# Inverse decays of the chunk beyond in turn 12 of VectorE, their products a turn later on GpSimd, row sums in the next half

## The chip, the cores and the metric

The kernel runs on one core of a Trainium2 chip. What counts is the device time of one execution, in microseconds (us), as the median over runs.

## The reference

A linear attention with decaying state feeds a first MLP, whose result goes to a mixture of eight experts, one expert for each token.

```python
# r, k, v, w: (4, 8, 768, 48), u: (8, 48)
for t in range(S):
    cur = einsum('bhd,bhe->bhde', u[None] * kt, vt)
    y[:, :, t] = einsum('bhd,bhde->bhe', rt, state + cur)
    state = wt[:, :, :, None] * state + einsum('bhd,bhe->bhde', kt, vt)
x = y of all heads, as (3072, 384)
h = x @ w_in                                      # 384 -> 2048
x = (maximum(h, 0) + alpha * minimum(h, 0)) @ w_out
logits = x @ w_gate                               # 8 experts
out = softmax weight of the best expert * (maximum(x @ w1[e], 0) @ w2[e])   # 384 -> 1024 -> 384
```

## The kernel before

The 3072 tokens are four batches of 768. Attention and first MLP go by halves of 384 tokens, eight of them, numbered 0 to 7 (`g` in the code); a half has three chunks (`c`) of 128 tokens. While the first MLP of one half runs, the attention of the next half is computed between its steps. The MLP of a half has 16 turns, 0 to 15 (`f`): turn `f` multiplies one block of 128 hidden features. After the halves, the experts run slot by slot; that part is not touched.

Every value is kept as a high and a low float16 part, so each product is three matmuls, and each evacuation has a part for ScalarE (high) and one for VectorE or GpSimd (low).

**A turn on each engine.** The order on each engine is written out by hand, turn by turn, and engines meet by semaphores.
- TensorE (`body` under `block.tensor`): the hidden product of turn f+3 (L1675 to L1678), a piece of attention, the output product of turn f (L1687 to L1689). The piece is scores of chunk c in turns 0, 4, 8 (L1622); the transpose of the decayed keys in turns 1, 5, 9 (L1613), which waits for the first att_l; attend in turns 2, 6, 10 (L1631 to L1653); the transpose of y in turns 3, 7, 11 (L1607), which waits for VectorE's y rows. Where the next half is odd, its third chunk has no state to update, and so no L1613; L1613 of the third chunk therefore stands in halves 1, 3 and 5 alone.
- ScalarE: `hidden_neg` (L786, the step of the turn), `hidden_high` of the turn before (L793, writes gh), then the turn's own: `decayed_keys` (L719, four scalings of kt) of chunk 1 in turn 1, chunk 2 in turn 5, and of the first chunk of the half after next in turn 13; `rows_out` in turn 2 (L755), which copies the finished rows of the half before out of PSUM and waits until all three scatters of older rows have landed; `unit_high` (L839 and L841), which scales a piece of expert weights that a DMA of SyncE's queue has brought, in turns 0, 4, 6, 8, 9, 10, 12 and 14.
- VectorE: the step of the turn (L1267), which waits for L786; masks (L1088) and the first att_l (L1095) in turns 3, 7, 11; the second att_l, `low_k` in 4, 8, 12; state and `y_rows` (L1134) in 5, 9, 13. Between them stand the decays: `decays` (L1015, four scans) make the products of w along a chunk, `inverses` (L1025 the reciprocal of every second, L1030 the others by a product with w) their inverses; `row_sums` (L1080) add up r*k*u by heads.
- GpSimd: `hidden_low` (L594), which waits for gh of its turn; `decayed_k` (L545, kt = k times the inverses, waits for L1030), `decayed_q` (L549), `row_products` (L556), `row_weights` (L562, what row_sums wait for), `diagonal` (L571), `unit_low` (L588), and in turns 12, 13 and 15 a `scatter` each (L580), which starts an indirect DMA of finished rows.

**Which chunk where.** In half g the first two chunks of half g+2 (in the code `b + 1, half`, chunks 0 and 1) are prepared from turn 8 on: decays of chunk 0 in turn 8, of chunk 1 in turn 12, their inverses in turns 10 and 14, products on GpSimd from turn 11 on. The third chunk of half g+1 (`nb, nh`, chunk 2) gets its decays in turn 0 and inverses in turn 1. The parts of half g+2 exist in halves 0 to 5; half 6 prepares nothing beyond half 7.

**SyncE's queue.** SyncE issues loads in one fixed order (`middle`). Each waits until its buffer is free. `load_tok` waits for `c_copied`, which the row sums raise (L1080); `load_w` for `inv_done`, which the inverses raise (L1030); `load_rk` for `qt_done` (L549). What stands behind a waiting load waits too. So the load of expert weights for turn 12 (`load_hu(j + 3)`) stands behind `load_tok(b, half, 1)`, which waits for the row sums of turn 10; and `load_tok(b, half, 2)` is followed by the next half's `load_w` and `load_rk`.

Of the kernel before, what the change touches and what calls it, by code (L numbers as in the profile page):

```python
# [76 lines left out]
def build(nc, w, rk_in, rk_tok, v, u, w_in, alpha, w_out, w_out_t, w_gate, w_exp, out):  # L77
    ctx = ExitStack()
    with ctx:
# [433 lines left out]
        def _(pool):  # L513
# [44 lines left out]
            def row_weights(b, half, c):  # L558

                m, at = 6 * b + 3 * half + c, (half + c) % 2  # L560
                pool.wait_ge(rk_done, m + 1)
                pool.tensor_tensor(tok[:, at, 1, :], tok[:, at, 0, :], u_rep[:, :], ALU.mult).then_inc(ku_done, 1)  # L562
# [50 lines left out]
            def body(b, first, last):  # L613
                for half in range(2):
                    g = 2 * b + half
                    start, end = first and half == 0, last and half == 1
                    lows, unit = LO_AT_START if start else LO_AT, FIRST_UNIT[g]
                    nb, nh = b + half, 1 - half
                    for f in range(NF):
                        hidden_low(g, f)  # L620
                        if g >= 2 and f == 0:
                            unit_low(unit - 2)
                        if end and f == 1:
                            unit_low(unit - 1)
                        if start:
                            if f == 1:
                                row_products(nb, nh, 0)
                            if f == 2:
                                row_weights(nb, nh, 0)
                            if f == 4:  # L630
                                decayed_k(nb, nh, 1)
                            if f == 5:
                                decayed_q(nb, nh, 1)
                            if f == 8:
                                decayed_k(nb, nh, 2)
                            if f == 9:
                                decayed_q(nb, nh, 2)
                        elif not end:
                            if f == 1:
                                decayed_k(nb, nh, 2)  # L640
                            if f == 2:
                                decayed_q(nb, nh, 2)
                        if g >= 2 and not end and f == 2:
                            unit_low(unit - 1)
                        if not end:
                            if f in (3, 7, 11):
                                diagonal(nb, nh, f // 4)
                            if f in (3, 6):
                                row_products(nb, nh, f // 3)
                            if f in (4, 9):  # L650
                                row_weights(nb, nh, f // 4)
                        if f in lows and not end:
                            unit_low(unit + lows.index(f))
                        if not last:
                            if f == 11:
                                decayed_k(b + 1, half, 0)
                            if f == 12:
                                decayed_q(b + 1, half, 0)
                            if f == 13:
                                row_products(b + 1, half, 0)  # L660
                            if f == 14:
                                row_weights(b + 1, half, 0)
                                decayed_k(b + 1, half, 1)
                            if f == 15:
                                decayed_q(b + 1, half, 1)
                        if not start and not end and f in (12, 13, 15):
                            scatter(g - 1, (12, 13, 15).index(f))
                        if end and f >= 9 and f < 12:
                            scatter(g - 1, f - 9)

            body(0, True, False)
            for b in range(1, B - 1):
                body(b, False, False)
# [320 lines left out]
        def _(dve):  # L994
# [264 lines left out]
            def mlp(b, half, first, last):  # L1259
                g = 2 * b + half  # L1260
                start, end = first and half == 0, last and half == 1
                nb, nh = b + half, 1 - half
                for f in range(NF):
# [6 lines left out]
                    if not end:  # L1270
# [4 lines left out]
                        if start and f == 1:  # L1275
                            w_in_low(0, 1)
                        if not start and f == 1:
                            inverses(nb, nh, 2)
                        if f == 2:
                            v_low(nb, nh, 0)  # L1280
# [32 lines left out]
                    if not last:  # L1313
                        if f == 8:
                            decays(b + 1, half, 0, b_hid[f][:, 0:C])
                        if f == 12:
                            decays(b + 1, half, 1, b_hid[f][:, 0:C])
                    if start and f == 4:
                        w_out_low(0, 1)
# [12 lines left out]
                        dve.tensor_copy(lane[:, :], iota_i[:, 8:9])  # L1332
                        dve.tensor_copy(next_row[:, :], iota_i[:, 16:16 + NE + 1]).then_inc(dve_const, 1)
                    if not last:
                        if f == 10:
                            inverses(b + 1, half, 0)
                        if f == 14:
                            inverses(b + 1, half, 1)
                        if f == 15:
                            row_sums(b + 1, half, 0)  # L1340
                    if start and f == 15:
                        dve.wait_ge(dve_const, 3)
                    if not start and not end:
# [558 lines left out]
```

## Time and profile before

| what | value |
|---|---|
| median of 3 runs | 787.7 us (787.44 to 795.22) |
| the profiled execution | 791.64 us |
| its span | 789.8 us |
| mean granted clock of TensorE | 0.979 of full speed |
| TensorE busy | 737.8 us (93%) |
| VectorE busy | 469.9 us (59%) |
| GpSimd busy | 391.7 us (50%) |
| ScalarE busy | 364.5 us (46%) |

The span is what the profiler's records cover; the execution's own time is 1.8 us longer. Times in the trace count from the start of the span. PE is TensorE, DVE VectorE, ACT ScalarE, POOL GpSimd, SPq SyncE's queue. A bracket at the end of a row of the order in time is how long the engine stood idle before it, and what ended that. `x4` is a row that merges four instructions. L12 is line 12 of the kernel before. Half 2 runs from about 182 to 243 us, half 3 to 305, half 4 to 366, half 6 from 428 to 488.

### The profile page before, as it was taken

To read this page: it belongs to the slowest core of one execution; us is meant where nothing else is said; L and a number is where in the kernel's file an instruction comes from. 1 tells how busy PE (TensorE), PEld (TensorE's weight loads), DVE (VectorE), ACT (ScalarE), POOL (GpSimd) and SP (SyncE) were. 2 spreads that over 40 slices of the span, in tenths; PEclk is the share of its full clock that TensorE was granted. 3 is DMA by queue.
4 is the path that set the end of the run, shared out by engine and by line. 5 is a ranking of instruction groups with operands and counts; after the bars stand their busy time and mean duration, and the time that the engine had idled before them with its cause. 6 is when DMAs were issued, how large, how long until landed. Compare 5 with 4: busy or idle time off the path is not lost.

```text
span 789.8 us, 17773 instructions
## 1 busy us (share of the span) xinstructions
PE 737.8 (93%) x6779; PEld 518.4 (66%) x6779; DVE 469.9 (59%) x959; ACT 364.5 (46%) x734; POOL 391.7 (50%) x372
## 2 busy tenths in 40 slices
PE   4689989989999989999989999997999999999995
PEld 3447655656765666665666666656787878878783
DVE  7995877677768777786786763464433333333331
ACT  3652576647646756646756664462121221212210
POOL 6452567769759759778768875352010101101011
PEclk9987999999999999999999999998999999999998
DMA  8838318372653653645545245797799776776763
GB/s 345 330 131 236 134 62 298 110 250 92 220 213 119 231 211 121 230 140 193 193 151 180 80 160 191 285 419 271 259 394 381 282 246 223 239 263 214 251 232 115
DMA packets 42838, 171.61 MB, mean 217 GB/s; under 512 B 5214, under 2 KB 13152, under 8 KB 37120
## 3 DMA queue, kind: packets, MB, share of 16 engines
q1 hardware_dynamic: 30160, 108.18, 38.8%
q10 hardware_dynamic: 9072, 52.09, 18.7%
q0 software_dynamic: 3520, 10.17, 3.3%
q8 instruction: 58, 0.95, 0.5%
q14 instruction: 28, 0.23, 0.1%
HBM read 133.87 MB, written 37.33 MB: 217 GB/s over the span
## 4 chain that ended last, share of the span: by engine, by line
PE 66%; DMA 8%; DVE 7%; POOL 5%; issue 5%; ACT 3%; SPq 1%; ACTq 1%; POOLq 0%; DVEq 0%
PE bank L1687 5%; PE bank L1689 5%; PE bank L1688 5%; PE bank L1675 5%; PE bank L1676 5%; PE bank L1678 5%; PE bank L1833 4%; PE bank L1831 4%; PE bank L1832 4%; PE bank L1796 4%; PE bank L1797 4%; PE bank L1798 4%; DMA arena<-w_exp_dram 4%; PE bank L1647 2%; DMA route_rows<-xrow,pos 2%
## 5 line engine op out<-in xcount | busy, mean ns | idle before, releaser
L594 POOL TENSOR_TENSOR act_buf<-act_buf 128x384 f16<-128x384 f32 x128 | 119.6, 934 | 148.7 <-ACT act_buf L793 147.8
L1267 DVE SCALAR_TENSOR_TENSOR act_buf<-neg,slope,bank 128x384 f32<-128x384 f32 x128 | 77.8, 608 | 89.4 <-ACT neg L786 88.9
L1687 PE MATMUL bank<-arena,act_buf 128*128 128x392 f16 x384 | 128.2, 334 | 1.5 <-POOL act_buf L594 1.0
L682 POOL DMA_INDIRECT out_dram<-neg,dest x28 | 27.6, 984 | 203.0 <-DVE neg L1520 195.4
L1689 PE MATMUL bank<-arena,act_buf 128*128 128x392 f16 x384 | 128.1, 334 | 0.0
L1688 PE MATMUL bank<-arena,act_buf 128*128 128x392 f16 x384 | 128.1, 334 | 0.0
L1675 PE MATMUL bank<-xh,arena 128*128 128x384 f16 x384 | 126.8, 331 | 1.3 <-DVE act_buf L1267 0.6
L1676 PE MATMUL bank<-xl,arena 128*128 128x384 f16 x384 | 126.7, 331 | 0.0
L1796 PE MATMUL bank<-shared,arena 128*128 128x128 f16 x672 | 116.5, 221 | 1.4 <-DMA arena<-expert_split 1.4
L1797 PE MATMUL bank<-shared,arena 128*128 128x128 f16 x672 | 116.5, 221 | 0.0
L1798 PE MATMUL bank<-shared,arena 128*128 128x128 f16 x672 | 116.4, 221 | 0.0
L786 ACT ACTIVATE neg<-bank 128x384 f32<-128x384 f32 x128 | 62.4, 488 | 104.2 <-PE bank L1678 102.1
L588 POOL TENSOR_TENSOR arena<-arena 128x768 f16<-128x768 f32 x52 | 89.8, 1727 | 0.0
L1678 PE MATMUL bank<-xh,arena 128*128 128x384 f16 x384 | 83.6, 327 | 0.0
L1459 DVE SCALAR_TENSOR_TENSOR shared<-bank,shared 128x512 f16<-128x512 f32 x56 | 38.7, 691 | 67.8 <-ACT shared L947 67.7
L1831 PE MATMUL bank<-arena,shared 128*128 (+1 forms) x224 | 73.0, 326 | 0.0
L1832 PE MATMUL bank<-arena,shared 128*128 (+1 forms) x224 | 73.0, 326 | 0.0
L1833 PE MATMUL bank<-arena,shared 128*128 (+1 forms) x224 | 73.0, 326 | 0.0
L947 ACT ACTIVATE shared<-bank 128x512 f16<-128x512 f32 x56 | 33.4, 597 | 85.1 <-PE bank L1798 85.1
L1796 PEld LDWEIGHTS bank<-shared,arena 128*128 128x128 f16 x672 | 66.7, 99 | 2.0 <-DMA arena<-expert_split 2.0
L793 ACT ACTIVATE act_buf<-act_buf 128x384 f16<-128x384 f32 x128 | 66.1, 517 | 1.7 <-DVE act_buf L1267 1.7
L1797 PEld LDWEIGHTS bank<-shared,arena 128*128 128x128 f16 x672 | 66.6, 99 | 0.3
(174 smaller groups left out, 1552.3 us busy)
## 6 DMA issues: line engine op xcount, KB each, us to landing
arena<-expert_split ACTq DMA_DIRECT2D x29, 1536.0 KB, 8.2
arena<-w_exp_dram SPq DMA_DIRECT2D x32, 768.0 KB, 7.5
expert_split<-arena SPq DMA_DIRECT2D x32, 768.0 KB, 5.4
arena<-expert_split SPq DMA_DIRECT2D x9, 1536.0 KB, 10.4
arena<-rk_in_dram SPq DMA_DIRECT2D x24, 512.0 KB, 5.5
arena<-rk_tok_dram SPq DMA_DIRECT2D x24, 384.0 KB, 3.6
arena<-w_dram SPq DMA_DIRECT2D x24, 256.0 KB, 6.4
shared<-route_rows ACTq DMA_DIRECT2D x31, 197.0 KB, 2.7
```

Source lines behind the costliest of these rows:

```text
L594: pool.tensor_tensor(gl[:, f % 4, :], gf[:, f % 4, :], gh[:, f % 4, :], ALU.subtract).then_inc(gl_done, 1)
L1675: pe.matmul(at, wih[:, k, fs], xh[:, half, k, :], start=(k == 0), stop=False)
L1676: pe.matmul(at, wih[:, k, fs], xl[:, half, k, :], start=False, stop=False)
L1678: done = pe.matmul(at, wil[:, k, fs], xh[:, half, k, :], start=False, stop=(k == KD - 1))
L1687: pe.matmul(at, gh[:, f % 4, ts], woh[:, f, :], start=(f == 0), stop=False)
L1688: pe.matmul(at, gh[:, f % 4, ts], wol[:, f, :], start=False, stop=False)
L1689: last = pe.matmul(at, gl[:, f % 4, ts], woh[:, f, :], start=False, stop=(f == NF - 1))
L1796: pe.matmul(at, wh, x2h[:, n % 2, ks], start=(k == 0), stop=False)
L1797: pe.matmul(at, wh, x2l[:, n % 2, ks], start=False, stop=False)
L1798: last = pe.matmul(at, wl, x2h[:, n % 2, ks], start=False, stop=(k == KD - 1))
L1831: pe.matmul(at, hth[:, n % 2, fs], wh, start=(f == 0), stop=False)
L1832: pe.matmul(at, htl[:, n % 2, fs], wh, start=False, stop=False)
```

## The change

The moves, all in halves 0 to 5 unless said otherwise:
- VectorE: the inverses of the first chunk of half g+2 go from the end of turn 10 into turn 12, ahead of the decays of its second chunk.
- GpSimd: `decayed_k` of this chunk goes from turn 11 to 12, `decayed_q` from 12 to 13, `row_products` from 13 to 14, `row_weights` from 14 to 15. `decayed_k` and `decayed_q` of the second chunk stay in turns 14 and 15.
- VectorE: the row sums of this chunk go from turn 15 to turn 1 of the next half, ahead of the inverses of the third chunk. (In halves 1 to 6.)

```diff
--- before.py
+++ after.py
@@ -652,16 +652,15 @@
                         if f in lows and not end:
                             unit_low(unit + lows.index(f))
                         if not last:
-                            if f == 11:
+                            if f == 12:
                                 decayed_k(b + 1, half, 0)
-                            if f == 12:
+                            if f == 13:
                                 decayed_q(b + 1, half, 0)
-                            if f == 13:
+                            if f == 14:
                                 row_products(b + 1, half, 0)
-                            if f == 14:
-                                row_weights(b + 1, half, 0)
                                 decayed_k(b + 1, half, 1)
                             if f == 15:
+                                row_weights(b + 1, half, 0)
                                 decayed_q(b + 1, half, 1)
                         if not start and not end and f in (12, 13, 15):
                             scatter(g - 1, (12, 13, 15).index(f))
@@ -1275,6 +1274,7 @@
                         if start and f == 1:
                             w_in_low(0, 1)
                         if not start and f == 1:
+                            row_sums(nb, nh, 0)
                             inverses(nb, nh, 2)
                         if f == 2:
                             v_low(nb, nh, 0)
@@ -1314,6 +1314,7 @@
                         if f == 8:
                             decays(b + 1, half, 0, b_hid[f][:, 0:C])
                         if f == 12:
+                            inverses(b + 1, half, 0)
                             decays(b + 1, half, 1, b_hid[f][:, 0:C])
                     if start and f == 4:
                         w_out_low(0, 1)
@@ -1332,12 +1333,8 @@
                         dve.tensor_copy(lane[:, :], iota_i[:, 8:9])
                         dve.tensor_copy(next_row[:, :], iota_i[:, 16:16 + NE + 1]).then_inc(dve_const, 1)
                     if not last:
-                        if f == 10:
-                            inverses(b + 1, half, 0)
                         if f == 14:
                             inverses(b + 1, half, 1)
-                        if f == 15:
-                            row_sums(b + 1, half, 0)
                     if start and f == 15:
                         dve.wait_ge(dve_const, 3)
                     if not start and not end:
```

Lines of the changed kernel behind 663 count from one to three less than those of the kernel before (L1025 is L1024, L1267 is L1266).

VectorE from behind the row sums of turn 10 in half 3, before (L1025 and L1030 inverses, L1267 the step of a turn, L1088 masks, L1095 att_l, L1101 low_k, L1015 decays):

```order
L1025 RECIPROCAL arena<-arena 128x256
L1030 TENSOR_TENSOR arena<-arena 128x256
L1197 TENSOR_TENSOR place<-place,oh 128x24
L1267 SCALAR_TENSOR_TENSOR act_buf<-neg,slope,bank 128x384
L1088 TENSOR_TENSOR bank<-bank,earlier 128x512 x2
L1095 SCALAR_TENSOR_TENSOR att_l<-bank,att_h 128x512
L1201 TENSOR_REDUCE posf<-place 128x3
L1207 CAST pos<-posf 128x3
L1267 SCALAR_TENSOR_TENSOR act_buf<-neg,slope,bank 128x384
L1095 SCALAR_TENSOR_TENSOR att_l<-bank,att_h 128x512
L1101 SCALAR_TENSOR_TENSOR ktok_l<-bank,ktok_h 128x512
L1015 SCALAR_TENSOR_TENSOR arena<-arena,bank 128x128 x4
```

The same piece of the changed kernel:

```order
L1196 TENSOR_TENSOR place<-place,oh 128x24
L1266 SCALAR_TENSOR_TENSOR act_buf<-neg,slope,bank 128x384
L1087 TENSOR_TENSOR bank<-bank,earlier 128x512 x2
L1094 SCALAR_TENSOR_TENSOR att_l<-bank,att_h 128x512
L1200 TENSOR_REDUCE posf<-place 128x3
L1206 CAST pos<-posf 128x3
L1266 SCALAR_TENSOR_TENSOR act_buf<-neg,slope,bank 128x384
L1094 SCALAR_TENSOR_TENSOR att_l<-bank,att_h 128x512
L1100 SCALAR_TENSOR_TENSOR ktok_l<-bank,ktok_h 128x512
L1024 RECIPROCAL arena<-arena 128x256
L1029 TENSOR_TENSOR arena<-arena 128x256
L1014 SCALAR_TENSOR_TENSOR arena<-arena,bank 128x128 x4
```

The two instructions of the inverses have gone from between the row sums and turn 11 to between low_k and decays.

VectorE from turn 15 of half 3 to turn 1 of half 4, before (L1080 row sums, L1025 and L1030 the third chunk's inverses):

```order
L1267 SCALAR_TENSOR_TENSOR act_buf<-neg,slope,bank 128x384
L1080 TENSOR_REDUCE c_sb<-arena 128x8
L1267 SCALAR_TENSOR_TENSOR act_buf<-neg,slope,bank 128x384
L1015 SCALAR_TENSOR_TENSOR arena<-arena,bank 128x128 x4
L1267 SCALAR_TENSOR_TENSOR act_buf<-neg,slope,bank 128x384
L1025 RECIPROCAL arena<-arena 128x256
L1030 TENSOR_TENSOR arena<-arena 128x256
L1267 SCALAR_TENSOR_TENSOR act_buf<-neg,slope,bank 128x384
L1036 SCALAR_TENSOR_TENSOR arena<-arena 128x384
```

And now:

```order
L1266 SCALAR_TENSOR_TENSOR act_buf<-neg,slope,bank 128x384 x2
L1014 SCALAR_TENSOR_TENSOR arena<-arena,bank 128x128 x4
L1266 SCALAR_TENSOR_TENSOR act_buf<-neg,slope,bank 128x384
L1079 TENSOR_REDUCE c_sb<-arena 128x8
L1024 RECIPROCAL arena<-arena 128x256
L1029 TENSOR_TENSOR arena<-arena 128x256
L1266 SCALAR_TENSOR_TENSOR act_buf<-neg,slope,bank 128x384
L1035 SCALAR_TENSOR_TENSOR arena<-arena 128x384
```

The row sums have moved behind the decays of the third chunk, into turn 1.

GpSimd from behind its step of turn 12 to its last scatter, in halves 1 to 5, before (L594 the step of a turn, L545 decayed_k, L549 decayed_q, L556 row products, L562 row weights, L580 a scatter):

```order
L549 TENSOR_TENSOR shared<-arena 128x512
L580 DMA route_rows<-xrow,pos 25728x394
L594 TENSOR_TENSOR act_buf<-act_buf 128x384
L556 TENSOR_TENSOR arena<-arena 128x384
L580 DMA route_rows<-xrow,pos 25728x394
L594 TENSOR_TENSOR act_buf<-act_buf 128x384
L562 TENSOR_TENSOR arena<-arena,u_rep 128x384
L545 TENSOR_TENSOR shared<-arena 128x512
L594 TENSOR_TENSOR act_buf<-act_buf 128x384
L549 TENSOR_TENSOR shared<-arena 128x512
L580 DMA route_rows<-xrow,pos 25728x394
```

And now, from the same place:

```order
L545 TENSOR_TENSOR shared<-arena 128x512
L580 DMA route_rows<-xrow,pos 25728x394
L594 TENSOR_TENSOR act_buf<-act_buf 128x384
L549 TENSOR_TENSOR shared<-arena 128x512
L580 DMA route_rows<-xrow,pos 25728x394
L594 TENSOR_TENSOR act_buf<-act_buf 128x384
L556 TENSOR_TENSOR arena<-arena 128x384
L545 TENSOR_TENSOR shared<-arena 128x512
L594 TENSOR_TENSOR act_buf<-act_buf 128x384
L562 TENSOR_TENSOR arena<-arena,u_rep 128x384
L549 TENSOR_TENSOR shared<-arena 128x512
L580 DMA route_rows<-xrow,pos 25728x394
```

One instruction more, L545 of the first chunk, stands between the step of turn 12 and the last scatter; L549, L556 and L562 each stand a turn later.

## Rows read from the trace of the kernel before

**Rows 1.** Who TensorE waited for: us in total, times, longest us.
```profile
PE bank L1613 <- DVE att_l L1095: 11.6, 7, 3.1
```

**Rows 2.** Half 1: stretch, length, busy time of five engines, granted clock, DMA share, GB/s.
```profile
162.00:178.00 16.00, 13.86 (x108) 8.82 (x107) 10.87 (x22) 8.52 (x19) 8.28 (x9) 0.89 0.77 273
```

**Rows 3.** Order of time in half 3: start, us, engine, line, operation [idle before, releaser].
```profile
280.09 0.49 ACT L786 ACTIVATE neg<-bank 128x384 f32<-128x384 f32 x1 [2.67 <-PE bank L1678]
...
283.45 1.74 DVE L1025 RECIPROCAL arena<-arena 128x256 f32<-128x256 f32 x1
...
285.22 0.59 DVE L1030 TENSOR_TENSOR arena<-arena 128x256 f32<-128x256 f32 x1
...
287.28 0.60 DVE L1267 SCALAR_TENSOR_TENSOR act_buf<-neg,slope,bank 128x384 f32<-128x384 f32 x1
...
289.90 0.66 PE L1613 MATMUL bank<-ident,shared 128*128 128x128 f32 x4 [2.14 <-DVE att_l L1095]
...
293.35 0.84 ACT L839 ACTIVATE arena<-arena 128x768 f32<-128x768 f32 x1 [2.16 <-DMA arena<-w_exp_dram]
...
297.18 0.55 DVE L1134 SCALAR_TENSOR_TENSOR ytok<-bank,cv 128x384 f32<-128x384 f32 x1
...
298.52 0.49 PE L1607 MATMUL bank<-ident,ytok 128*128 128x128 f32 x3
```

**Rows 4.** The same for half 6, whose turn 10 holds no inverses.
```profile
466.12 0.49 ACT L786 ACTIVATE neg<-bank 128x384 f32<-128x384 f32 x1 [2.67 <-PE bank L1678]
...
470.54 0.60 DVE L1267 SCALAR_TENSOR_TENSOR act_buf<-neg,slope,bank 128x384 f32<-128x384 f32 x1
...
481.17 0.49 PE L1607 MATMUL bank<-ident,ytok 128*128 128x128 f32 x3
```

**Rows 5.** Chain of work in order of time, half 2: start us, us, what.
```profile
219.70 0.02 ACT neg L786
...
222.59 0.56 DVE c_sb L1080
...
225.23 7.92 DMA arena<-w_exp_dram
...
233.18 0.85 ACT arena L839
...
235.84 0.56 DVE ytok L1134
```

**Rows 6.** Order of time on ScalarE, half 0 turn 9 and half 2 turn 13.
```profile
89.53 0.69 ACT L719 ACTIVATE shared<-shared,arena 128x128 f32<-128x128 f32 x2 [2.67 <-POOL shared L545]
...
235.17 0.51 ACT L793 ACTIVATE act_buf<-act_buf 128x384 f16<-128x384 f32 x1
```

**Rows 7.** Order of time, half 2 turn 12 to half 3 turn 1: GpSimd, ScalarE, TensorE.
```profile
236.63 1.18 POOL L549 TENSOR_TENSOR shared<-arena 128x512 f32<-128x512 f32 x1
...
238.99 0.93 POOL L594 TENSOR_TENSOR act_buf<-act_buf 128x384 f16<-128x384 f32 x1
...
247.34 1.00 POOL L580 DMA_INDIRECT route_rows<-xrow,pos  x1 [0.16 <-issue]
...
251.73 1.27 ACT L755 ACTIVATE xrow<-bank 128x392 f32<-128x392 f32 x3 [1.99 <-DMA route_rows<-xrow,pos]
...
256.37 0.66 PE L1613 MATMUL bank<-ident,shared 128*128 128x128 f32 x4 [0.46 <-DVE att_l L1095]
```

**Rows 8.** The same, half 3 turn 15 to half 4 turn 1.
```profile
308.29 0.99 POOL L580 DMA_INDIRECT route_rows<-xrow,pos  x1 [0.16 <-issue]
...
312.89 1.27 ACT L755 ACTIVATE xrow<-bank 128x392 f32<-128x392 f32 x3 [1.12 <-DMA route_rows<-xrow,pos]
...
317.78 0.60 PE L1613 MATMUL bank<-ident,shared 128*128 128x128 f32 x4
```

**Rows 9.** Order of time on VectorE, half 2 turn 15 and half 3 turn 1.
```profile
243.96 0.55 DVE L1080 TENSOR_REDUCE c_sb<-arena 128x8 f32<-128x384 f32 x1 [2.28 <-POOL arena L562]
...
248.73 3.32 DVE L1030 TENSOR_TENSOR arena<-arena 128x256 f32<-128x256 f32 x1
```

## The prediction

> **What bounds the kernel now.** I read TensorE's waits first, then its granted clock, then the order of time on each engine around the turns that the change touches, and last the chain of work that ended last. The change lives in the first two thirds of the span, eight halves of sixteen turns (numbered 0 to 7 and 0 to 15), in which TensorE runs almost without a gap. The largest of its waits there is the transpose of the decayed keys, L1613, for VectorE's att_l: 11.6 us in seven waits [rows 1]. In half 3 one of them is 2.14 us (row 289.90 [rows 3]); halves 1 and 5 have the same. In half 1 it was followed by a stretch at a granted clock of 0.89 over 16 us, so in a part of it at 1.2 instead of 2.4 GHz: 0.11 x 16 = 1.8 us lost [rows 2].
>
> The cause stands on VectorE just before. In turn 10 it runs the inverses of a chunk that is needed only in the next half, L1025 for 1.74 us and L1030 for 0.59 us, and its turn 11 starts at 287.28, 7.19 us after ScalarE's step of turn 10 (280.09) [rows 3]. Half 6 has no such inverses: there it is 470.54 - 466.12 = 4.42 us [rows 4], 2.77 less, more than the wait. So these inverses are what TensorE waits for.
>
> But a second chain lies just behind, without the inverses in it: row sums of the third chunk on VectorE (222.59), which free a buffer for SyncE; a load of expert weights behind that in SyncE's queue (225.23, 7.92 us); ScalarE's scaling of what it brought (233.18); ScalarE's and VectorE's steps of turn 13; and y rows of the third chunk, done at 235.84 + 0.56 = 236.40 [rows 5]. From ScalarE's step of turn 10 (219.70) that is 16.7 us. TensorE comes to its transpose of y after 481.17 - 466.12 = 15.05 us in half 6 [rows 4], so a half loses about 1.7 us to this chain whatever happens in turn 10.
>
> **The change, part by part.**
> Inverses of the first chunk, turn 10 to turn 12: 1.74 + 0.59 = 2.3 us leave the path in front of the masks, and the 2.14 us at L1613 go. What is late next is the load chain. In half 3 y rows start at 297.18, behind ScalarE's 293.35, which waited 2.16 us for the load, and take 0.55 us: the transpose of y can't start before about 297.75, where it starts at 298.52 now [rows 3]. Of 2.14 us an odd half keeps 0.8. In an even half this transpose waits for y rows already, so nothing is gained. In turn 12 the inverses cost VectorE nothing: up to the end of turn 12 its work is the same sum, and its turn 13 waits for ScalarE, that is for the load. SyncE's load of decays for the third chunk waits for these inverses and goes out 2 to 4 us later; it is needed in the next half, so 0. Out of the expert load's way it may let that land up to 0.5 us earlier; I take 0.
>
> Products on GpSimd one turn later: ScalarE scales the keys of this chunk in its turn 13, and its order is not changed. GpSimd's turn 12 begins only when ScalarE, in turn 13, has written gh (235.17 + 0.51 = 235.7 [rows 6]), and it now holds the product kt. So ScalarE must stand still for a GpSimd step and a product. The same pairing exists in half 0, and there ScalarE waited 2.67 us for L545 [rows 6]; as nothing else delays GpSimd here, I take 2.3 us. Turns 14 and 15 of ScalarE and 13 to 15 of GpSimd move with it. In addition GpSimd has one product more between its turn 13 and the last scatter: before, 247.34 - 238.99 = 8.35 us; now the q product (1.18 us) comes on top, 9.5 us [rows 7]. Turn 13's gh now comes at about 235.7 + 2.3 (kt) + 1.4 (four scalings, two took 0.69 [rows 6]) + 0.9 (the step of turn 14 and gh) = 240.3. The last scatter then starts at 240.3 + 9.5 = 249.8 in place of 247.34, 2.5 us late. In odd half 3 turn 12's gh is there 2.5 us after the scaling of the load, as in half 2 (235.7 - 233.18), at 295.85; 14.1 us on is 309.95, in place of 308.29 [rows 8]: 1.7 us late.
>
> What waits for that scatter? ScalarE's copy of the finished rows, L755, in turn 2 of the next half; behind it ScalarE's turn 3, then masks, att_l and L1613 of the first chunk; TensorE's first output product waits for L755 too. From scatter to L755 it is 4.4 us (251.73 - 247.34) and 4.6 us (312.89 - 308.29), from L755 to L1613 4.6 us (256.37 - 251.73, with a wait) and, where L1613 didn't wait, 4.9 us (317.78 - 312.89) [rows 7, 8]. From an even half to an odd one there is no slack: 2.5 us late is 2.5 us lost. From an odd half to an even one there is 0.3 to 0.6 us, so that of 1.7 us some 1.1 to 1.4 are lost; with the 0.8 us that TensorE was ahead used up, I take 1.1.
>
> Row sums from turn 15 to turn 1: a wait of 2.28 us for GpSimd's row weights leaves turn 15 [rows 9]. But the weights now come in GpSimd's turn 15, one product ahead of the scatter, at 249.8 - 0.2 - 1.2 = 248.4. Row sums (0.55 us) and L1025 follow, so L1030 of the third chunk starts near 250.7 instead of 248.73 [rows 9]. It took 3.32 us there, GpSimd being without a pause, and ends when GpSimd pauses, which is 2.5 us later than now. That is the same 2.5 us by another road, and not added.
>
> The Trainium skill, SBUF — State Buffer, section SBUF: two separate sides, says that a VectorE op with two SBUF inputs and a GpSimd op take turns for whole instructions, and whichever starts first keeps the other out. By that L1030 would wait for one GpSimd instruction; at 3.32 us it outlasted several, a GpSimd step being 0.93 us [rows 7], so the measurement goes further than the rule, and by the rule alone this road would cost about 1 us less.
>
> Half 0: its wait in turn 10 goes too, but turn 1 of half 1 starts behind GpSimd's loaded turns 12 to 15, whose sum of work is the same, so I take 0.
>
> Sum by crossings from half to half. 0 to 1: 0. 1 to 2: +1.1 less the 1.8 us of clock, -0.7. 2 to 3: +2.5. 3 to 4: +1.1. 4 to 5: +2.4. 5 to 6: +1.1. Together +6.4. The profiled execution took 791.6 us with a span of 789.8 and would take 798.0; the median of the runs is 787.7, 3.9 below it, and by the same step 794.1, say 794.
>
> Bounds. Low: ScalarE's wait is hidden and GpSimd's lateness is only the one product, 1.2 us: lost twice, nothing at the odd crossings, and the clock's 1.8 gained: +0.6. High: the loads that the row sums free go out just in front of the scatter, which lands 1 us later at five crossings (+5), and the clock falls twice more (+3.6): +15. So 788 to 803 for this case.
>
> **The rivals.**
> Faster: nothing takes the place of the waits. For it: the plain cause in turn 10. Against it: the load chain of rows 5. It would give 11.6 + 1.8 = 13.4 us less, 774.
>
> Even: the odd halves keep their 0.8 us (2.4), half 1 its 1.8, and GpSimd finds the time for its later product in its pauses, so that crossings cost nothing. For it: turns 11 and 12 lose a product. Against it: that room lies ahead of the moved work, which can't start before gh. 787.7 - 2.4 - 1.8 = 783.5.
>
> Clearly slower: the scatter decides, and it collides with loads. Row sums free a load of SyncE's and two behind it; where they go out less than 2 us before the scatter, L755 comes 1 us later still at five crossings: +6.4 + 5 = +11.4, 799.
>
> That the change doesn't do what it says is excluded by the order shown above.
>
> **How the numbers follow.** Forecast 0.45, even 0.22, faster 0.13, clearly slower 0.20. A measurement here tells about 1% (7.9 us) from nothing. Faster by over 1% (below 779.8): 0.13. The forecast stands at +0.8%, two thirds of it within 1%: 0.22 + 0.30 = 0.52 the same, 0.15 + 0.20 = 0.35 slower (above 795.6). The range of 781 to 802 leaves out the faster rival and the far end.
>
> **What would show it.** Right: L1613 of the third chunk without its 2.14 us; ScalarE's L719 of turn 13 waiting over 2 us for L545; the last scatter 1.7 to 2.5 us later against ScalarE's turn 13; new or longer waits of TensorE in turns 0 and 1 at L1687 and L1613. Wrong: L755 and TensorE's waits at the crossings as before, or y's transpose earlier than the load chain allows.

## The result and the profile after

The changed kernel took 802.79 us (median of 4 runs, 800.84 to 807.53), the kernel before 788.62 us beside it: a ratio of 1.0171, 95% interval 1.013 to 1.0212, so 14 us slower. The profiled execution took 801.47 us with a span of 799.7 and a granted clock of 0.971, where it was 791.64, 789.8 and 0.979.

I had forecast 794 us, with a range of 781 to 802. The time fell 0.8 us outside it, on the side of the rival "clearly slower".

What TensorE waited for, after (us in total, times, longest):

```profile
PE bank L1684 <- ACT xrow L754: 9.0, 3, 3.3
PE bank L1604 <- DVE ytok L1133: 8.4, 6, 2.5
PE bank L1610 <- DVE att_l L1094: 6.7, 4, 3.2
```

The waits of L1613 of [rows 1] are 6.7 us where they were 11.6; its line is L1610 now. In their place stand 9.0 us for ScalarE's copy of the finished rows, L754, all at crossings from one half to the next. The kernel before has one such wait, of 0.46 us.

ScalarE's waits, after:

```profile
ACT shared L718 <- POOL shared L545: 28.1, 10, 5.6
...
ACT arena L838 <- DMA arena<-w_exp_dram: 27.1, 6, 5.2
...
ACT xrow L754 <- DMA route_rows<-xrow,pos: 21.8, 5, 5.8
```

And before, the two that answer to the last two lines:

```profile
ACT arena L839 <- DMA arena<-w_exp_dram: 14.8, 6, 3.2
...
ACT xrow L755 <- DMA route_rows<-xrow,pos: 7.3, 4, 2.9
```

The first line is the pairing that the prediction named: L718 in turn 13 waits 2.3 to 2.6 us for GpSimd's k product, six times (the other four, in halves 0 and before, were there already). The wait for the scattered rows has trebled, from 7.3 to 21.8 us. The wait for the expert load has grown from 14.8 to 27.1 us: ScalarE gets there earlier, and the load does not.

Busy time of TensorE, its weight loads, VectorE, ScalarE and GpSimd, granted clock, DMA share and GB/s: halves 2 to 6 and one crossing, after,

```profile
182.00:488.00 306.00, 288.64 (x2339) 188.50 (x2337) 222.07 (x426) 186.63 (x389) 222.86 (x200) 0.98 0.49 166
252.00:256.00 4.00, 3.47 (x14) 1.74 (x15) 2.96 (x5) 3.11 (x8) 2.16 (x3) 0.60 0.00 0
```

and halves 2 to 6 before:

```profile
182.00:488.00 306.00, 297.61 (x2431) 195.55 (x2430) 221.49 (x439) 194.25 (x403) 232.12 (x207) 1.00 0.51 174
```

In these 306 us TensorE stands still for 17.4 us where it stood for 8.4, and it has lost 2% of the granted clock, about 6 us, where it had lost none. The second line shows where: behind the wait at the crossing the clock is 0.60 over four us, so a part of them ran at 1.2 instead of 2.4 GHz.

The crossing from half 2 to half 3 on all engines (start, us, engine, line, operation, idle before and releaser):

```profile
229.62 0.84 ACT L838 ACTIVATE arena<-arena 128x768 f32<-128x768 f32 x1 [4.24 <-DMA arena<-w_exp_dram]
...
232.89 0.55 PE L1604 MATMUL bank<-ident,ytok 128*128 128x128 f32 x3 [0.89 <-DVE ytok L1133]
...
234.39 1.28 ACT L718 ACTIVATE shared<-shared,arena 128x128 f32<-128x128 f32 x4 [2.26 <-POOL shared L545]
...
244.85 0.55 DVE L1079 TENSOR_REDUCE c_sb<-arena 128x8 f32<-128x384 f32 x1 [1.37 <-POOL arena L562]
...
245.49 0.33 SPq L367 DMA_DIRECT2D arena<-rk_tok_dram  x1
...
246.12 1.00 POOL L580 DMA_INDIRECT route_rows<-xrow,pos  x1 [0.16 <-issue]
...
247.10 3.71 DVE L1029 TENSOR_TENSOR arena<-arena 128x256 f32<-128x256 f32 x1
...
251.88 1.27 ACT L754 ACTIVATE xrow<-bank 128x392 f32<-128x392 f32 x3 [5.69 <-DMA route_rows<-xrow,pos]
...
252.53 0.48 PE L1684 MATMUL bank<-arena,act_buf 128*128 128x392 f16 x1 [3.22 <-ACT xrow L754]
...
253.46 0.53 PE L1684 MATMUL bank<-arena,act_buf 128*128 128x392 f16 x1
```

From top to bottom: the expert load comes, ScalarE scales it (229.62); TensorE gets its y rows (232.89); ScalarE waits 2.26 us for the k product (234.39); row sums (244.85) let SyncE's three loads go (245.49), 0.63 us ahead of the last scatter (246.12); the scatter takes 5.76 us until L754 starts (251.88); TensorE has waited 3.22 us for that, and then issues its products 0.33 us apart (three, from 252.53 to 253.46, take 0.93 us; in the kernel of experiment 10, at the full clock, the same three take 0.51). L1029, which ran 3.32 us [rows 9], takes 3.71.

Half 3, turns 11 to 13, and its end:

```profile
287.94 0.60 PE L1610 MATMUL bank<-ident,shared 128*128 128x128 f32 x4
...
292.17 0.43 DVE L1029 TENSOR_TENSOR arena<-arena 128x256 f32<-128x256 f32 x1
...
293.82 0.84 ACT L838 ACTIVATE arena<-arena 128x768 f32<-128x768 f32 x1 [4.29 <-DMA arena<-w_exp_dram]
...
298.25 0.55 PE L1604 MATMUL bank<-ident,ytok 128*128 128x128 f32 x3 [1.58 <-DVE ytok L1133]
...
298.92 1.28 ACT L718 ACTIVATE shared<-shared,arena 128x128 f32<-128x128 f32 x4 [2.60 <-POOL shared L545]
...
310.65 0.99 POOL L580 DMA_INDIRECT route_rows<-xrow,pos  x1 [0.16 <-issue]
...
316.43 1.27 ACT L754 ACTIVATE xrow<-bank 128x392 f32<-128x392 f32 x3 [4.88 <-DMA route_rows<-xrow,pos]
...
317.07 0.49 PE L1684 MATMUL bank<-arena,act_buf 128*128 128x392 f16 x1 [2.41 <-ACT xrow L754]
```

L1610 of the third chunk starts without its 2.14 us of [rows 3]. L1029 runs in 0.43 us in turn 12. But the transpose of y (298.25) waits 1.58 us: its scaling (293.82) waited 4.29 us for the load.

The same crossing in its steps, half 2 to 3, each a difference of two starts:

| step | before | after |
|---|---|---|
| scaling of the load (turn 12) to keys (turn 13) | 2.40 | 4.77 |
| keys to last scatter | 11.76 | 11.73 |
| last scatter to rows out (L755, L754) | 4.39 | 5.76 |
| together | 18.55 | 22.26 |

In half 3 to 4 they are 2.41, 12.53, 4.60 before and 5.10, 11.73, 5.78 after: 19.54 and 22.61.

### The profile page after: what moved, and what is told of

Same layout as the page of the kernel before. It is cut to its first block, busy times and chain, and to the rows that moved or that the text cites. A ratio compares the mean times of both kernels' runs of the same rounds, so it can differ in the third digit from the quotient of the medians.

```text
span 799.7 us, 17773 instructions
## 1 busy us (share of the span) xinstructions
PE 743.0 (93%) x6779; PEld 519.3 (65%) x6779; DVE 474.1 (59%) x959; ACT 363.7 (45%) x734; POOL 390.9 (49%) x372
## 3 DMA queue, kind: packets, MB, share of 16 engines
q10 hardware_dynamic: 9072, 52.09, 18.5%
## 4 chain that ended last, share of the span: by engine, by line
PE 56%; POOL 11%; issue 9%; DMA 9%; DVE 5%; ACT 4%; SPq 1%; ACTq 1%; POOLq 0%; DVEq 0%
PE bank L1828 4%; PE bank L1830 4%; PE bank L1829 4%; PE bank L1793 4%; PE bank L1795 4%; PE bank L1794 4%; PE bank L1684 4%; PE bank L1685 4%; PE bank L1686 4%; DMA route_rows<-xrow,pos 4%; PE bank L1672 4%; PE bank L1673 4%; PE bank L1675 4%; POOL act_buf L594 3%; DMA arena<-w_exp_dram 3%
## 5 line engine op out<-in xcount | busy, mean ns | idle before, releaser
L594 POOL TENSOR_TENSOR act_buf<-act_buf 128x384 f16<-128x384 f32 x128 | 120.4, 940 | 159.3 <-ACT act_buf L792 158.4
L1684 PE MATMUL bank<-arena,act_buf 128*128 128x392 f16 x384 | 130.1, 339 | 10.4 <-ACT xrow L754 9.0
L1266 DVE SCALAR_TENSOR_TENSOR act_buf<-neg,slope,bank 128x384 f32<-128x384 f32 x128 | 77.8, 608 | 103.9 <-ACT neg L785 103.7
L1685 PE MATMUL bank<-arena,act_buf 128*128 128x392 f16 x384 | 129.9, 338 | 0.0
L1686 PE MATMUL bank<-arena,act_buf 128*128 128x392 f16 x384 | 129.7, 338 | 0.0
```

Source lines behind the costliest of these rows:

```text
L594: pool.tensor_tensor(gl[:, f % 4, :], gf[:, f % 4, :], gh[:, f % 4, :], ALU.subtract).then_inc(gl_done, 1)
L1684: pe.matmul(at, gh[:, f % 4, ts], woh[:, f, :], start=(f == 0), stop=False)
L1685: pe.matmul(at, gh[:, f % 4, ts], wol[:, f, :], start=False, stop=False)
L1686: last = pe.matmul(at, gl[:, f % 4, ts], woh[:, f, :], start=False, stop=(f == NF - 1))
```

## The experiments

Theory A: GpSimd's products a turn later make ScalarE's turn 13 wait, and that makes the crossings late. Theory B: VectorE's two moves cost the time. Below, "the changed kernel" is the measured one; ratios are against the kernel before.

**1 to 4: parts of the change.** The first undoes the products alone:

```diff
-f == 12: decayed_k(b + 1, half, 0)
-f == 13: decayed_q(b + 1, half, 0)
-f == 14: row_products(b + 1, half, 0)
-f == 15: row_weights(b + 1, half, 0)
+f == 11: decayed_k(b + 1, half, 0)
+f == 12: decayed_q(b + 1, half, 0)
+f == 13: row_products(b + 1, half, 0)
+f == 14: row_weights(b + 1, half, 0)
```

> Inverses in turn 12 and row sums in the next half as changed, GpSimd's products back in their old turns (L545 in turn 11, row weights in turn 14). Theory A (the products one turn later are the cause: ScalarE's wait of 2.3 us in turn 13 and one more product ahead of the last scatter): ScalarE's L718 of turn 13 waits for nothing, the last scatter starts 2.4 us earlier against ScalarE's turn 13 than in the changed kernel, L754 waits under 3 us, time 787 to 792. Theory B (the row sums in turn 1 are the cause, because the loads that they free go out beside the scatter): scatter to L754 stays at 5.8 us as in the changed kernel, L754 holds TensorE's L1684 in turn 0, time 795 or more. Theory C (the inverses in turn 12 delay VectorE's turn 13): y's transpose waits 1.6 us or more in every half as in the changed kernel, time above 797.

784.3 us, ratio 0.9946 (0.992 to 0.9972), 3 us below what theory A had expected. The late products are the whole loss and more: without them the change gains 0.5%. Its crossing from half 2 to 3:

```profile
229.16 0.84 ACT L839 ACTIVATE arena<-arena 128x768 f32<-128x768 f32 x1 [4.75 <-DMA arena<-w_exp_dram]
...
232.43 0.55 PE L1605 MATMUL bank<-ident,ytok 128*128 128x128 f32 x3 [1.41 <-DVE ytok L1134]
...
243.34 1.00 POOL L580 DMA_INDIRECT route_rows<-xrow,pos  x1 [0.16 <-issue]
...
247.68 1.27 ACT L755 ACTIVATE xrow<-bank 128x392 f32<-128x392 f32 x3 [1.95 <-DMA route_rows<-xrow,pos]
```

From scaling to L755 it is 18.52 us, as before. The transpose of y waits 1.41 us, and the scaling 4.75 for its load.

The second undoes the row sums alone:

```diff
 f == 15 (VectorE):
+row_sums(b + 1, half, 0)
 next half, f == 1:
-row_sums(nb, nh, 0)
```

> Inverses in turn 12 and GpSimd's products a turn later as changed, row sums back in turn 15. VectorE then waits in turn 15 for row weights that GpSimd makes in its own turn 15. Theory A: the scatter is as late as in the changed kernel, TensorE still waits in turns 0 and 1; time 798 to 806. Theory B: SyncE's loads go out ahead of the scatter by 2 us or more again, scatter to L755 falls from 5.8 to some 4.5 us, which takes 1.2 us off each of four crossings: 797 or less, unless VectorE's new wait in turn 15 (3 to 4 us) gives it back; that would show as masks of turn 3 later than L755's chain.

805.4 us, 1.0213 (1.0166 to 1.026). That is 2.6 us above the changed kernel, with intervals that overlap: putting the row sums back cures nothing. In turn 15 they wait for the row weights:

```profile
DVE c_sb L1079 <- POOL arena L562: 37.9, 15, 7.5
```

The third has the inverses in turn 12 and nothing else changed against the kernel before, the fourth the row sums in the next half and nothing else:

> Only the inverses of the first chunk beyond go to turn 12; GpSimd's products and the row sums stand where they stood before. L545 in GpSimd's turn 11 then waits for VectorE's turn 12. Theory A: GpSimd has that time (it stood idle 3.3 us in turn 11 and 2.7 us in turn 12), ScalarE's L719 of turn 13 waits for nothing, L1613 of the third chunk loses its 2.14 us, y's transpose waits for the load chain instead; 783 to 788. Theory C: 795 or more.

> Only the row sums go from turn 15 to turn 1 of the next half; all else as before, so row weights are ready in GpSimd's turn 14. Theory A: little happens: VectorE loses a wait of 1.7 to 2.3 us in turn 15 and does 0.55 us more in turn 1; 785 to 791. Theory B: the loads behind row sums go out beside the scatter, scatter to L755 rises from 4.5 to 5.8 us, TensorE waits at L1687 in turn 0 of halves 3 and 5; 793 or more.

784.8 us (0.9938, 0.9906 to 0.9971) and 788.4 us (0.999, 0.9963 to 1.0016). Both lie where theory A had them. The inverses bring the gain of the first experiment, and the row sums show neither gain nor cost. Theory B is out.

**5: the three loads behind the scatter.** In the changed kernel, SyncE:

```diff
 load_rk(b, half, 2)
+sp.wait_ge(scattered, UPD + 16 * NC * g)
 load_tok(b, half, 2)
```

> The changed kernel, with SyncE's loads behind the row sums held until the last scatter of the half has landed. If the collision of loads and scatter makes up what the forecast lacked: scatter to L754 falls from 5.8 to under 4.6 us at the crossings from half 2 to 5, which gives back 1.2 to 1.4 us each, 4 to 6 us together, and some of the stretches at the lower clock: 795 to 799. If the scatter is only late and its flight doesn't matter: time as the changed kernel, 801 to 805.

800.0 us, 1.015 (1.0058 to 1.0242), between the two ranges expected. The crossing from half 4 to 5:

```profile
376.23 1.00 POOL L581 DMA_INDIRECT route_rows<-xrow,pos  x1 [0.16 <-issue]
...
377.21 3.73 DVE L1030 TENSOR_TENSOR arena<-arena 128x256 f32<-128x256 f32 x1
...
378.97 1.27 ACT L755 ACTIVATE xrow<-bank 128x392 f32<-128x392 f32 x3 [2.66 <-DMA route_rows<-xrow,pos]
...
378.98 0.33 SPq L367 DMA_DIRECT2D arena<-rk_tok_dram  x1
...
385.27 0.66 PE L1611 MATMUL bank<-ident,shared 128*128 128x128 f32 x4 [2.54 <-DVE att_l L1095]
```

Without the loads beside it, the scatter lets L755 go 2.74 us after its start (2.74 to 2.95 at four crossings), where that took 5.88 us here in the changed kernel. L1030 runs beside the scatter in both, so it isn't VectorE's operation that lengthens the flight. The Trainium skill, DMA: Bandwidth & Descriptors, section Anatomy of one DMA — SWDGE (gpsimd) path, fits such a transfer by 2.0 us and its bytes at 436 GB/s, for these 0.2 MB an estimate of some 2.5 us. The trace agrees within 0.5 us without the loads, and not beside them. Yet the median fell by 3 us only, which is less than the intervals can tell from nothing. L755 came at 378.97, and TensorE then waited 2.54 us at L1611 for att_l instead (14.0 us in seven such waits over the whole program): VectorE's L1030, 3.73 us beside a GpSimd that doesn't pause, had become the later road. The prediction had both roads, and had them equally long.

**6: ScalarE doesn't wait.** In the changed kernel its keys of turn 13 are scaled in turn 14, a turn behind the k product:

```diff
-if f == 13:
+if f == 14:
     decayed_keys(b + 1, half, 0)
```

> The changed kernel, with ScalarE's scalings of the keys in turn 14 instead of 13, so that ScalarE doesn't wait for GpSimd's product. If ScalarE's wait of 2.3 to 2.6 us is what makes the scatter late: GpSimd's turn 13 starts some 1.3 us earlier, the last scatter too, 1.3 us less at each of five crossings: 794 to 797. If the extra product on GpSimd decides alone, GpSimd runs from turn 12 to the scatter without a pause and the time falls by less than 3 us: 800 to 803.

792.7 us, 1.006 (1.0021 to 1.0099), faster than expected: 10 us less than the changed kernel, and still 8.4 us above the first experiment. From half 2 to 3:

```profile
227.08 0.84 ACT L838 ACTIVATE arena<-arena 128x768 f32<-128x768 f32 x1 [5.41 <-DMA arena<-w_exp_dram]
...
241.88 0.33 SPq L367 DMA_DIRECT2D arena<-rk_tok_dram  x1
...
242.50 1.00 POOL L580 DMA_INDIRECT route_rows<-xrow,pos  x1 [0.16 <-issue]
...
248.27 1.27 ACT L754 ACTIVATE xrow<-bank 128x392 f32<-128x392 f32 x3 [4.61 <-DMA route_rows<-xrow,pos]
```

From the scaling (227.08) to the last scatter it is 15.42 us, where the changed kernel has 16.50 and the kernel before 14.16. So at this crossing, of the 2.34 us by which the scatter is late, ScalarE's wait makes 1.08, and 1.26 stay without it: GpSimd now has the k product (1.30 us) behind its step of turn 12 and goes on to the scatter without a pause. The loads still go out 0.62 us ahead of the scatter, and it still takes 5.77 us to L754.

**7: only the k product back in turn 11**, the other three still a turn later.

```diff
-if f == 12:
+if f == 11:
     decayed_k(b + 1, half, 0)
```

> The changed kernel with the k product of the first chunk back in GpSimd's turn 11; the q product, the row products and the row weights stay a turn later. ScalarE's turn 13 then has its keys in time and should not wait for GpSimd's k product (now 28.1 us in 10). The q product still stands between turn 13 and the last scatter, as in the changed kernel. Theory A (the wait of ScalarE and the product ahead of the scatter both count, the wait for most): about 790 us, 1.16 us at five crossings above the 784.3 of the kernel with all products back. Rival B (the lateness of the row weights and the row sums behind them costs the time, not ScalarE): 797 us or more.

785.8 us, 0.9948 (0.9917 to 0.9979), within 1.5 us of the kernel with all four back and 4 us below what theory A expected. Half 2 to 3:

```profile
240.63 0.55 DVE L1079 TENSOR_REDUCE c_sb<-arena 128x8 f32<-128x384 f32 x1
...
241.03 1.00 POOL L580 DMA_INDIRECT route_rows<-xrow,pos  x1 [0.16 <-issue]
...
241.27 0.33 SPq L367 DMA_DIRECT2D arena<-rk_tok_dram  x1
...
245.44 1.28 ACT L754 ACTIVATE xrow<-bank 128x392 f32<-128x392 f32 x3 [2.01 <-DMA route_rows<-xrow,pos]
```

So of the four late products the k product alone is the cause. The q product only changes its turn: it stands between the keys and the last scatter with turn 12 or with turn 13, and from keys (229.26 here) to scatter it is 11.77 us both here and in the first experiment. The k product costs twice, by ScalarE's wait for it and by its own time on GpSimd (experiment 6), and it brings the loads in front of the scatter. Here GpSimd has the same order from the row weights to the scatter as in the changed kernel, but the row sums wait for nothing (240.63), the loads follow the scatter by 0.24 us, and it takes 4.41 us to L754.

**8 to 11: the expert load first.** In SyncE's queue:

```diff
-load_tok(b, half, 1)
-load_v(b, half, 1)
 store_hu(j + 1)
 load_hu(j + 3)
+load_tok(b, half, 1)
+load_v(b, half, 1)
```

so that the load for turn 12 doesn't stand behind one that waits for the row sums of turn 10. First with the first experiment's kernel, then with the kernel before:

> As e1 (inverses in turn 12, row sums in turn 1, products in their old turns), and in SyncE's queue the expert store and load for turn 12 go ahead of the two loads that wait for the row sums of turn 10. If this load chain takes back what the moved inverses free (2.0 to 3.0 us at y's transpose in e1): L1605 waits under 0.5 us in halves 1 to 5, L839 of turn 12 waits under 1.5 us, and the time falls by 5 to 8 us against e1: 776 to 780. If something else holds y rows: 782 to 786 as e1.

> The kernel before, with only that reordering of SyncE's queue. The inverses in turn 10 still hold L1613 by 2.14 us in three halves; the load chain held y's transpose in even halves by some 1.7 us (0.6 of it shown as a wait). Expected 784 to 788, that is 1 to 4 us less than before: less than f3 gains over e1, since the inverses hide the load chain in odd halves.

772.7 us (0.9792, 0.9717 to 0.9867), 3 us below its expected range, and 788.3 us (0.9979, 0.994 to 1.0018). By the ratios the inverses and row sums alone gain 4 us, the load order alone 2, which is not clear of noise, and both together 16. Halves 2 to 6 of the first:

```profile
182.00:480.00 298.00, 298.00 (x2445) 197.57 (x2444) 208.08 (x439) 194.94 (x399) 231.84 (x206) 1.00 0.53 178
```

TensorE is busy for 298 of 298 us at the full clock. Then the same order with the changed kernel, and with the third experiment's:

> The changed kernel with the expert load for turn 12 ahead of load_tok and load_v in SyncE's queue. With the products in their old turns this order brought 11.6 us (784.3 to 772.7). Theory A: the products' loss is at the crossings, the load chain's in turns 12 and 13 of the same half, so both add: 803 less about 12, 791 us, and ScalarE's wait for the k product is still above 2 us in a half. Rival B: the gain of the load order is swallowed, since the half then waits at the crossing for GpSimd all the same: 800 us or more.

> The kernel before with the inverses in turn 12 and the expert load ahead of load_tok and load_v; row sums in turn 15 as before. Theory A: the row sums' place does not matter by itself: 773 us, within 2 us of the same kernel with the row sums in the next half (772.7). Rival C: with TensorE ahead, VectorE's wait for the row weights in turn 15 (2.3 us a half) comes onto the path: 776 to 783 us.

The second gave 772.0 us (0.9799, 0.9738 to 0.9859): the row sums' place doesn't matter, as expected. The first gave 776.8 us (0.9821, 0.9771 to 0.9871), and both theories had it wrong by far, 791 and 800. The late products cost 18.5 us with the old load order (802.8 less 784.3) and 4 with the new one (776.8 less 772.7). ScalarE waits as before, it just doesn't matter:

```profile
ACT shared L718 <- POOL shared L545: 27.4, 10, 5.9
...
ACT xrow L754 <- DMA route_rows<-xrow,pos: 10.1, 5, 2.2
```

The crossing from half 2 to 3 of this kernel shows why:

```profile
221.15 0.83 ACT L838 ACTIVATE arena<-arena 128x768 f32<-128x768 f32 x1
...
226.48 1.28 ACT L718 ACTIVATE shared<-shared,arena 128x128 f32<-128x128 f32 x4 [2.27 <-POOL shared L545]
...
227.70 0.49 PE L1604 MATMUL bank<-ident,ytok 128*128 128x128 f32 x3
...
238.43 1.00 POOL L580 DMA_INDIRECT route_rows<-xrow,pos  x1 [0.16 <-issue]
...
238.78 0.33 SPq L367 DMA_DIRECT2D arena<-rk_tok_dram  x1
...
242.89 1.28 ACT L754 ACTIVATE xrow<-bank 128x392 f32<-128x392 f32 x3 [1.94 <-DMA route_rows<-xrow,pos]
...
243.99 0.34 PE L1684 MATMUL bank<-arena,act_buf 128*128 128x392 f16 x1
```

From scaling (221.15) to L754 (242.89) it is 21.74 us, nearly the 22.26 of the changed kernel. But the scaling now stands 6.55 us ahead of TensorE's transpose of y (227.70), where it stood 3.27 ahead. The sum for four kernels, in us, at this crossing (0.65 us is from the start of L754 to the first product that may follow):

| | before | changed | products back | changed, load first |
|---|---|---|---|---|
| scaling to transpose of y (ScalarE's lead) | 3.26 | 3.27 | 3.27 | 6.55 |
| scaling to L754 and 0.65 on | 19.20 | 22.91 | 19.17 | 22.39 |
| so ready after the transpose of y | 15.94 | 19.64 | 15.90 | 15.84 |
| TensorE gets there after | 16.35 | 16.42 | 16.35 | 16.29 |
| slack | 0.4 | -3.2 | 0.45 | 0.45 |

Where the load comes late, TensorE's transpose of y is tied to it, and ScalarE's lead is pinned at 3.3 us: whatever is added behind the scaling comes out at the crossing in full beyond 0.4 us. Untied, the lead is 6.6 us and takes nearly all of it in. A part comes from the landing too: here the loads go out 0.35 us behind the scatter, and it takes 4.46 us to L754. With 5.76 us, by these rows, TensorE would have waited 0.9 us here, an estimate.

## Why the prediction was wrong, by its steps

- **The waits in turn 10 and what is late next.** Right. L1610 of the third chunk lost its 2.14 us, and the transpose of y in half 3 waits for the load chain (298.25). That the inverses in turn 12 cost nothing is right too (experiments 1 and 3). That half 0 would give 0 was wrong: at the first transpose of half 1 the changed kernel is 4.0 us ahead, the third experiment 4.4, the fourth 0.6. At the transpose of half 0 in front of turn 10 (82.36 before, 79.64 after) they are 2.7, 1.8 and 1.1 ahead already, which is start-up; so half 0 gives 1.3 us in the changed kernel and 2.5 in the third experiment.
- **ScalarE's wait of 2.3 us in turn 13.** Right: 2.26 and 2.60 us.
- **The last scatter 2.5 and 1.7 us later.** Right as a sum, measured from the scaling: 16.50 against 14.16 us, so 2.3, and 16.83 against 14.94, so 1.9. Right in its parts too: from GpSimd's step of turn 13 (236.64) to the scatter it is 9.48 us, where I had 9.5. Experiment 6 parts the 2.3 us of the even half another way, 1.1 for ScalarE's wait and 1.3 for the k product on GpSimd; in half 3 it took nothing off (16.89 against 16.83 us).
- **From scatter to L755, "4.4 and 4.6 us".** This step failed. I carried the old landing over: 5.76, 5.78 and 5.88 us came. My high bound had 1 us more here, and the rival asked for loads less than 2 us ahead of the scatter; they were 0.6 us ahead. What decides is when the loads go out against the scatter: with the first of them 0.6 us ahead of it the scatter takes 5.8 to 6.1 us to L754 (changed kernel, experiment 6), with it 0.35 us behind 4.4 to 4.7 (experiment 10), with the loads held back until it has landed 2.7 to 3.0 (experiment 5). In the kernel before the first two loads went 2.7 and 2.3 us ahead. Now the row sums wait for the row weights (1.37 us before 244.85), and the weights stand one product ahead of the scatter; where GpSimd comes earlier against VectorE (experiments 7 and 10), VectorE's step of turn 1 holds the row sums instead, and the loads fall behind the scatter.
- **The clock.** This term failed too. I had two more falls in the high bound, none in the forecast. Three came, each behind a wait of 2.4 to 3.3 us at a crossing (252, 317, 382), on top of the one near 170. Behind 252.53 nine products took 2.8 us instead of 1.5, and behind 382.81 the lower clock lasted some 5 us. Mean clock over the span: 0.029 x 799.7 = 23 us lost against 0.021 x 789.8 = 17. I forecast half 1's fall gone; it is still there (TensorE waits 2.47 us for y rows at 170.24), since with the wait at L1613 gone the load chain makes the same gap. But a wait of this length doesn't bring a fall each time: in experiment 2 TensorE waited 2.5, 2.8 and 2.8 us for L754 at three crossings, with a granted clock of 1.00 over the five to six us from each, and that kernel was no faster.
- **The sum.** By the first transposes of the halves the crossings cost +1.1, +3.4, +3.3, +4.8 and +1.6 us, 14.2 together; I had -0.7, +2.5, +1.1, +2.4, +1.1, so 6.4. With the 4.0 us ahead of half 1 that makes 10 between the two traces. Against my sum 7.8 us are missing. The falls of the clock at three crossings cost about 4 us (the way from the first output product of a half to its first transpose of the keys is 0.7, 1.4 and 2.0 us longer, with short waits at that transpose gone), the fall in half 1 that I had gone 1.8, and the landing 3.1 (1.4, 1.2 and 0.6). These come to 1.1 us too much; a part of that is the slack of 0.4 us at the even crossings, which I had put at nothing. The even crossings are 1 to 2.4 above mine, by the landing and the clock. From half 3 to 4 the scatter is 1.9 late, the landing 1.2 longer, and the slack was 0.3 to 0.6, so TensorE waits 2.41 us, and loses some 1.5 by the clock.
- **From the traces to the median.** Here luck had a part. Between the two profiled executions I had forecast +6.4 us and +9.8 came. The median had been 3.9 us below the profiled execution, and I carried that over; in the changed kernel it is 1.3 above. That is 5 of the 8.8 us by which 802.8 misses the forecast. The base was low too: 25 later runs of the kernel before, beside experiments 1 to 4, have a median of 789.9 us, where I had started from 787.7.
- **The other road, "the same 2.5 us".** Right, and it bounds what mending the landing can give (experiment 5). Of the rule of the Trainium skill, SBUF — State Buffer, section SBUF: two separate sides, that a VectorE op with two SBUF inputs and a GpSimd op exclude each other for an instruction at a time: L1029 took 3.71 us from 247.10, while GpSimd went through a 0.93, a 1.64 and a 0.91 us instruction without a pause, and 0.43 us in turn 12. One instruction's wait would have been at most 1.64. The trace doesn't agree with a turn each.
- **The rivals.** "Clearly slower" gave 799 us by the right mechanism, loads just in front of the scatter; but with these held back only 3 us return, so it is a part of the loss and not what makes it. "Faster" was priced too high: of the 11.6 us of [rows 1] only three waits of 2.14 us stand behind the inverses, and 3.15 us fall in half 0 (at 54.68) and stay. "Even" (783.5) is what the inverses do alone (784.8), and the 774 of "faster" is what they reach once the load chain that I held against it is cut (772.0), a cut that the rival did not have.

What stays open: what puts the loads ahead of the scatter in the changed kernel and behind it in experiments 7 and 10 was read from the traces, and not tried by itself; nor did a run hold TensorE's clock apart from the waits. Of the 4 us that the late products still cost with the new load order, 0.55 us a half stand in the traces from half 2 on, with a wait of 0.34 us at L1610 in each; the rest was not followed.

## What to carry to other kernels

A wait is paid where the chain behind it meets the bounding engine, and only beyond the lead that the chain has there. So before pricing an added wait, write down that lead on both sides of the change, and look for what pins it: here a load behind a waiting load in one queue pinned it, and the same late products cost 18 us in place of 4. Two cures on one path are priced together: here they gained 4 us and nothing clear of noise alone, and 16 together. And when a buffer is freed at another moment, look at what its load now runs into: here an indirect DMA that started among three loads of 1.15 MB in all took twice as long as without them.

## What the runs showed of the hardware

- A scatter of 0.2 MB started 0.6 us behind the first of three loads (384, 256 and 512 KB) released ScalarE some 3 us later than without them (5.8 against 2.8 us, changed kernel and experiment 5), started 0.35 us ahead of them 1.7 us later (4.5, experiment 10).
- A VectorE op with two SBUF operands, 0.43 us alone, took 2.7 to 3.7 us beside a GpSimd that didn't pause (2.74 in experiment 10, 3.71 in the changed kernel), longer than any of the GpSimd instructions beside it (at most 1.65).
- Behind waits of 3.2, 2.4 and 3.3 us TensorE's granted clock fell to 1.2 GHz for some 3 to 5 us, at three crossings of the changed kernel; behind waits of 2.5 to 2.8 us at the same place in experiment 2 it stayed at 1.00. From 182 to 480 us the changed kernel has 0.98, the kernel before and experiments 1, 7, 8, 10 and 11 have 1.00, experiments 3, 4 and 9 have 0.99.
